# Spreading two weights' maxima by small transfers, and normalising on other engines

**Profiler page.** The page is one execution under the profiler, slowest core; times in us unless marked ns, Lnnn a source line. Parts: engine busy times, 40 slices in busy tenths (PEclk is TensorE's granted clock), DMA queues, the critical chain, the costliest instruction groups (busy, mean ns, idle before and its releaser), DMA issues.

```text
span 563.5 us, 12006 instructions
## 1 busy us (share of the span) xinstructions
PE 555.2 (99%) x4484; PEld 435.6 (77%) x4484; DVE 435.2 (77%) x742; ACT 297.2 (53%) x570; POOL 234.1 (42%) x214
## 2 busy tenths in 40 slices
PE   9999999999999999999999999999999999999997
PEld 5899988666666666666566668888888888888886
DVE  2446789799785878878776889899887889785656
ACT  1345667555864526554346555756555466545442
POOL 2657982277520034423586633346223252231002
PEclk9999999999999999999999999999999999999999
DMA  7999893000055448996385561324931627435302
GB/s 243 340 371 369 316 346 86 2 20 1 19 80 182 173 128 227 238 262 198 113 252 148 99 208 53 126 71 114 216 131 67 206 85 204 111 126 169 114 1 76
DMA packets 83962, 88.65 MB, mean 157 GB/s; under 512 B 39994, under 2 KB 66370, under 8 KB 83268
## 3 DMA queue, kind: packets, MB, share of 16 engines
q1 hardware_dynamic: 81556, 83.14, 49.7%
q10 hardware_dynamic: 1872, 3.21, 1.6%
q0 software_dynamic: 480, 1.57, 0.9%
HBM read 65.09 MB, written 13.64 MB: 140 GB/s over the span
## 4 chain that ended last, share of the span: by engine, by line
PE 84%; DVE 11%; issue 2%; DMA 2%; ACT 1%; SPq 0%; POOL 0%; DVEq 0%; ACTq 0%; POOLq 0%
PE bank L818 34%; PE bank L921 19%; PE bank L839 16%; PE bank L617 3%; PE bank L587 2%; PE bank L628 2%; PE bank L694 2%; DMA arena<-w 2%; DVE arena L1731 1%; PE bank L638 1%; DVE arena L1662 1%; PE bank L600 1%; DVE arena L1477 1%; PE bank L762 1%; PE bank L945 1%
## 5 line engine op out<-in xcount | busy, mean ns | idle before, releaser
L818 PE MATMUL bank<-arena 128*128 128x256 f16 x2016 | 255.6, 273 | 1.5 <-DVE arena L1785 0.5
L818 PEld LDWEIGHTS bank<-arena 128*128 128x128 f16 x2016 | 196.1, 98 | 52.3 <-DVE arena L1785 1.5
L839 PE MATMUL bank<-arena 128*128 128x512 f16 x576 | 143.9, 379 | 0.1
L921 PE MATMUL bank<-arena 128*128 128x256 f16 x966 | 120.3, 273 | 0.0
L921 PEld LDWEIGHTS bank<-arena 128*128 128x128 f16 x966 | 94.5, 98 | 10.9
L839 PEld LDWEIGHTS bank<-arena 128*128 128x128 f16 x576 | 56.1, 98 | 43.3 <-issue 0.4
L2258 POOL TENSOR_TENSOR arena<-arena 128x256 f32<-128x256 f32 x23 | 20.9, 909 | 135.0 <-DVE arena L1889 129.7
L1863 DVE TENSOR_TENSOR arena<-arena 128x512 f16<-128x512 f32 (+1 forms) x70 | 55.2, 841 | 18.6 <-ACT arena L1290 18.6
L1210 ACT ACTIVATE arena<-arena 128x512 f16<-128x512 f32 x48 | 30.2, 629 | 46.4 <-DVE arena L1785 43.7
L1290 ACT ACTIVATE arena<-arena 128x512 f16<-128x512 f32 (+1 forms) x94 | 50.2, 572 | 1.8 <-DVE arena L1878 1.6
L1731 DVE SCALAR_TENSOR_TENSOR arena<-arena 128x512 f16<-128x512 f32 x48 | 36.0, 750 | 14.4 <-ACT arena L1210 14.4
(11 more groups left out here) (149 smaller groups left out, 818.3 us busy)
## 6 DMA issues: line engine op xcount, KB each, us to landing
arena<-fold_dram SPq DMA_DIRECT2D x24, 896.0 KB, 4.7
arena<-w SPq DMA_DIRECT2D x48, 256.0 KB, 5.7
arena<-w SPq DMA_DIRECT2D x24, 512.0 KB, 6.0
arena<-attn SPq DMA_DIRECT2D x15, 512.0 KB, 6.1
fold_dram<-arena SPq DMA_DIRECT2D x8, 896.0 KB, 4.9
arena<-attn SPq DMA_DIRECT2D x4, 1024.0 KB, 9.6
out<-arena SPq DMA_DIRECT2D x12, 256.0 KB, 5.8
x_near<-arena ACTq DMA_DIRECT2D x6, 256.0 KB, 6.1
```

Source lines behind the costliest of these rows:

```text
L818: last = nc.tensor.matmul(bank_, wst[:, i, wx, w, kt, :], xs[s % 2][:, x, ux, :, kt, :], start=not started and k == 0, stop=k == 5, skip_g ...
L839: last = nc.tensor.matmul(ops[t][:], hT[n % 2][:, half, hx, t * P:(t + 1) * P], wdn[:, i, wx, half * DM:(half + 1) * DM], start=first and ...
L921: last = nc.tensor.matmul(acc[q][:, HT * t:HT * t + HT], block_[:, P * t:P * t + P], wd2[:, m % 4, wx, SHARE_W[q], :], start=i == 0 and t ...
```

**Old kernel.**

- time, median of 3 runs: 564.3 us (563.59 to 565.47)
- the profiled execution: 565.33 us, span 563.5 us
- PE (TensorE matmul) busy: 555.2 us, 99%
- DVE (VectorE) busy: 435.2 us, 77%
- ACT (ScalarE) busy: 297.2 us, 53%
- POOL (GpSimd) busy: 234.1 us, 42%
- DVE in the chain that ended last: 11%
- PE in the chain that ended last: 84%
- PE stopped before L818 (the first network product), whole run: 1.5 us
- GpSimd's multiplication by the norm's weights, L2139: 12 of them, median 1716 ns
- VectorE's normalising, L1696: 19 of them, median 543 ns

**Computes.**

```python
def _moe_ref(x, w_ch1, w_ch2):
    X = np.fft.fft(np.fft.fft(x, axis=1), axis=2)
    u = x + np.real(X).astype(np.float32)
    mu = np.mean(u, axis=-1, keepdims=True)
    var = np.mean((u - mu) ** 2, axis=-1, keepdims=True)
    un = (u - mu) / np.sqrt(var + 1e-06)
    return (u + np.maximum(un @ w_ch1, 0.0) @ w_ch2).astype(np.float32)

def _moe2_ref(x, g_ln, w_ch1, w_ch2):
    mu = np.mean(x, axis=-1, keepdims=True)
    var = np.mean((x - mu) ** 2, axis=-1, keepdims=True)
    xn = (x - mu) / np.sqrt(var + 1e-06) * g_ln
    return (x + np.maximum(xn @ w_ch1, 0.0) @ w_ch2).astype(np.float32)
# batch 2, sequence 768, d_model 512, hidden 2048, all float32
```

**Change tried.** The third and fourth weight's maxima (and the norm's weights') no longer go through TensorE. ScalarE's queue writes the per-partition maxima to DRAM and reads them back as one row spread over all partitions (`send_maxima`, `fetch_maxima`); VectorE reduces that row (`all_maxima`). From stage 3 on ScalarE normalises (`normal`, a multiply-add with `shift` and `rs`) and VectorE multiplies by the norm's weights (`gain`). The scale of the norm's weights, the standard deviation and row scale of stage 4, and `out_scale(1)` stand at other places in the order.

```diff
--- before.py
+++ after.py
@@ -83,6 +83,7 @@
 W4_CHUNK = dict(zip(range(11, 19), range(SLOTS)))
 W3_CHUNK = {20: (0,), 21: (1,), 22: (2,), 23: (3, 4), 24: (5,), 26: (6,), 27: (7,)}
 SCALE_ORDER = (0, 1, 4, 2, 3)
+NORMAL = {GROUPS: {1: (0, 1), 4: (2, 3)}, GROUPS + 1: {3: (0, 1), 4: (2, 3)}}
 X_HI = {5: (0,), 6: (2, 3), 7: (5, 6)}, {5: (1,), 6: (4,)}
 X_FLIP = {5: (0,), 6: (1, 2, 3), 7: (4, 5, 6)}
 Q4, Q1, Q5, Q7, Q6, Q2, Q3 = range(7)
@@ -223,6 +224,7 @@
         raw4 = [part(177 * KB, SLOT), part(g2_at, SLOT)]
         sum4, spread4 = ring[0], part16(96 * KB, 2, 7, HT)
         raw3, sum3 = [raw4[0], ring[1], raw4[1]], [ring[0], ring[2], ring[3]]
+        spread_tops = part(181 * KB, 2 * P)
         loose, raw_max = part16(177 * KB, SLOT), ring[1]
         sum1 = [part((24 + 4 * c) * KB, SLOT) for c in range(6)] + raw4
         corner, corner16 = part(138 * KB, HT), part16(139 * KB, 2, HT)
@@ -238,6 +240,7 @@
         powrow_bank, kcol_bank = bank[4], bank[5]
 
         pow_dram = nc.dram_tensor("pow_dram", [H, PITCH], F32).ap()
+        tops_dram = nc.dram_tensor("tops_dram", [2, 2 * P], F32).ap()
         fold_dram = nc.dram_tensor("fold_dram", [SLOTS, P, 2 * 7 * HT], F16).ap()
         x_near, x_far = ([nc.dram_tensor(f"x_{name}{b}", [S // 2, DM], F32).ap() for b in range(B)]
                          for name in ("near", "far"))
@@ -256,6 +259,7 @@
         w_chunk_in = [[sem(f"w{m}_in{c}") for c in range(SLOTS)] for m in range(2)]
         fold_in, wmax_in = w_chunk_in[0][0:4], w_chunk_in[0][4:8]
         w3_in, w4_in, w3max_in = w_chunk_in[1][0:3], w_chunk_in[1][3:5], w_chunk_in[1][5]
+        tops_out, tops_in = w_chunk_in[1][6:8]
         zeroed, st_mul, ex_done = sem("zeroed"), sem("st_mul"), sem("ex_done")
         qd_done, kd_done = sem("qd_done"), sem("kd_done")
         qk_done, mask_done, kv_done, pv_done = sem("qk_done"), sem("mask_done"), sem("kv_done"), sem("pv_done")
@@ -333,12 +337,6 @@
 
         def tiles2(v):
             return v.rearrange("p (t n) -> p t n", t=2)
-
-        def turns(hi):
-            return {3: 4, 5: 3}.get(hi, hi)
-
-        def scales(hi):
-            return {3: 5, 5: 4}.get(hi, hi)
 
         def flips(s, n):
 
@@ -784,12 +782,12 @@
 
             def spread_rows(lo, hi, to=spare):
 
-                pe.wait_ge(wmax_done, scales(hi))
+                pe.wait_ge(wmax_done, hi)
                 nc.tensor.matmul(to[0:hi - lo, 384:512], wmax[:, lo:hi], ident, start=True, stop=True).then_inc(row_done, 1)
 
             def spread_back(lo, hi, to=spare):
 
-                pe.wait_ge(top_done, scales(hi))
+                pe.wait_ge(top_done, hi)
                 nc.tensor.matmul(to[:, 300:300 + hi - lo], ones[0:hi - lo, :], wtop[0:hi - lo, 0:hi - lo],
                                  start=True, stop=True).then_inc(wb_done, 1)
 
@@ -874,10 +872,6 @@
                     down(n - 1, 1, 1)
                 pe.wait_ge(p7_out, n + 1)
                 product(n, seventh[:, 0:HT], A22, T4, True, p4_done)
-                if n == TOPS4:
-                    spread_rows(3, 5)
-                if n == TOPS3:
-                    spread_rows(2, 3)
                 if before:
                     down(n - 1, 1, 2)
                 pe.wait_ge(u2_out, n + 1)
@@ -889,10 +883,6 @@
                     down(n - 1, 1, 3)
                     down(n - 1, 0, 0)
                     down(n - 1, 0, 1)
-                if n == TOPS4:
-                    spread_back(3, 5)
-                if n == TOPS3:
-                    spread_back(2, 3)
                 pe.wait_ge(z22_out, n + 1)
                 product(n, a, S4, B22, True, p3_done)
                 if before:
@@ -1119,6 +1109,21 @@
                 nc.scalar.activation(loose, ring[c % 4], ACT.Abs,
                                      accum_out=wmax_chunks[:, 3, c:c + 1]).then_inc(mag_done[2], 1)
 
+            def send_maxima(k):
+
+                lo, n = ((3, 2), (2, 1))[k]
+                act.wait_ge(wmax_done, 4 + k)
+                act.dma_start(tops_dram[k, 0:n * P].rearrange("(p m) -> p m", m=n), wmax[:, lo:lo + n]).then_inc(tops_out, 16)
+
+            def fetch_maxima(k):
+
+                n = (2, 1)[k]
+                act.wait_ge(tops_out, 32 + 16 * k)
+                if k == 1:
+                    act.wait_ge(wall_done, 4)
+                act.dma_start(spread_tops[:, 0:n * P], bass.AP(tops_dram.tensor, 2 * P * k, [[0, P], [1, n * P]])
+                              ).then_inc(tops_in, 16)
+
             def y_columns(f):
 
                 b, par, sin, dc = f // 8, f // 4 % 2, f // 2 % 2, f % 2
@@ -1188,9 +1193,11 @@
 
             def normal(s, tiles):
 
-                act.wait_ge(shift_done, s + 1)
+                act.wait_ge(shift_done, s + 1 - (s > 2))
+                if s > 2:
+                    act.wait_ge(xl_done, 7 * s)
                 for t in tiles:
-                    nc.scalar.activation(un32[t] if s == 0 else un[:, t, :], U[:, NT * s + t, :], ACT.Identity, bias=shift[:, t:t + 1],
+                    nc.scalar.activation(un32[t] if s == 0 else un[:, t, :], U[:, NT * (s % GROUPS) + t, :], ACT.Identity, bias=shift[:, t:t + 1],
                                          scale=rs[:, t:t + 1]).then_inc(un_done, 1)
 
             def hidden_hi(n, half):
@@ -1233,9 +1240,15 @@
                     q_rows(4)
                 for c in LARGEST4_ACT.get(n, ((),) * 3)[0]:
                     largest_magnitude(c)
+                if n == TOPS4:
+                    send_maxima(0)
+                if n == TOPS3:
+                    fetch_maxima(1)
                 if prep is not None:
                     if (s, i) in ((1, 2), (2, 1)):
                         deviation(prep)
+                    if n == SEVEN - 1:
+                        deviation(GROUPS + 1)
                     for k in X_FIRST[late].get(i, ()):
                         x_hi(prep, k)
                 act.wait_ge(p6_done, n + 1)
@@ -1243,6 +1256,8 @@
                 nc.scalar.activation(u2, a, ACT.Copy, scale=H_SCALE).then_inc(u2_out, 1)
                 if n == 3:
                     deviation(1)
+                if n == TOPS4:
+                    fetch_maxima(0)
                 if prep is not None and s != GROUPS:
                     for k in X_SECOND[late].get(i, ()):
                         x_hi(prep, k)
@@ -1251,6 +1266,8 @@
                 for c in W3_CHUNK.get(n, ()):
                     up_hi(1, c)
                 hidden_hi(n, 1)
+                if n == TOPS3 - 1:
+                    send_maxima(1)
                 if n in W4_CHUNK:
                     seven_hi(W4_CHUNK[n])
                 if n == 4:
@@ -1271,6 +1288,10 @@
                 hidden_hi(n, 0)
                 if n == 4:
                     normal(1, (2, 3))
+                if (s, i) == (2, 1):
+                    normal(3, (0, 1))
+                if (s, i) == (2, 2):
+                    normal(3, (2, 3))
                 for c in LARGEST4_ACT.get(n, ((),) * 3)[2]:
                     largest_magnitude(c)
 
@@ -1321,9 +1342,11 @@
                 nc.scalar.activation(c2, both[:], ACT.Copy, scale=H_SCALE2).then_inc(copy_out, 1)
                 for c in W3_CHUNK.get(n, ()):
                     up_hi(1, c, (0,))
-                if prep is not None and i == 2:
+                if i == 1 and s == GROUPS + 1:
                     deviation(prep)
                 if prep is not None:
+                    if i in NORMAL[s]:
+                        normal(prep, NORMAL[s][i])
                     for k in X_HI[0].get(i, ()):
                         x_hi(prep, k)
                 act.wait_ge(round_done, 4 * m + 3)
@@ -1492,9 +1515,9 @@
             def tops(lo, hi, frm=spare):
 
                 n = hi - lo
-                dve.wait_ge(row_done, turns(hi))
+                dve.wait_ge(row_done, hi)
                 nc.vector.tensor_reduce(top[0:n, :], frm[0:n, 384:512], AX.X, ALU.max).then_inc(og_done, 1)
-                dve.wait_ge(og_done, turns(hi))
+                dve.wait_ge(og_done, hi)
                 nc.vector.tensor_scalar(wtop[0:n, 0:n], ident[0:n, 0:n], top[0:n, 0:1], None,
                                         ALU.mult).then_inc(top_done, n)
 
@@ -1521,8 +1544,15 @@
 
             def walls(lo, hi, frm=spare):
 
-                dve.wait_ge(wb_done, turns(hi))
+                dve.wait_ge(wb_done, hi)
                 nc.vector.tensor_copy(wall[:, lo:hi], frm[:, 300:300 + hi - lo]).then_inc(wall_done, hi - lo)
+
+            def all_maxima(k):
+
+                lo, n = ((3, 2), (2, 1))[k]
+                dve.wait_ge(tops_in, 32 + 16 * k)
+                nc.vector.tensor_reduce(wall[:, lo:lo + n], spread_tops[:, 0:n * P].rearrange("p (q m) -> p m q", m=n),
+                                        AX.X, ALU.max).then_inc(wall_done, n)
 
             def power_of_two(m):
 
@@ -1584,7 +1614,7 @@
                 other = winv[:, 1:2]
                 if m == 1:
```

(65 more changed lines are left out.)

**After the run.** The kernel needs nearly the same time, 0.40% more.

The changed kernel takes 566.4 us (median of 20 runs, 563.97 to 568.66) beside 564.36 us for the kernel before (20 runs, 562.52 to 566.11). The ratio is 1.0040, 95% interval 1.0027 to 1.0054: slower by about 2 us, where 562.0 us had been forecast.

What follows compares the result with a forecast made beforehand. TensorE, busy for 99% of the span, was taken to bound the kernel. From 564.3 us, 1.5 us for the four products and 0.8 us for its stops were subtracted, giving 562.0 us, range 560.8 to 563.8.

Steps and rivals of the forecast that it cites:

- Removing the four small products: Four fp32 products spreading the third and fourth weight's maxima: 4 x 0.31 us plus a 0.28 us stop, about 1.5 us.
- The two stops of TensorE: TensorE's waits for VectorE, 0.54 us at 212.3 us and 0.46 us at 388.0 us: 0.8 of these 1.0 us counted.
- Small transfers "whose landing has several us of slack": The added small transfers lie beside the path, their landing having several us of slack; no cost in the sum.
- The way to the slower side: ScalarE or VectorE waits for a late small transfer, TensorE starves at two places: 567 us; slower by over 0.3%: 0.07.

**Why the prediction was wrong.**

**The cause.** The change made the kernel 2 us slower because it writes 128 single maxima, 4 bytes from each partition, to DRAM while large transfers are near. In the changed kernel's profile that write of 0.5 KB took 9.7 us to land. ScalarE, which works in order, stood 4.5 us before the copy that TensorE needed, and TensorE stopped for 2.1 us. A write for which nobody waits did harm too: added alone to a kernel without any spreading of the maxima, it moved the landing of the large write behind it from 5.0 to 7.8 us, ScalarE waited 2.13 us for that, and TensorE 1.13 us for ScalarE. With the second write made of pieces of 512 B, each in a place of its own, it landed in 1.8 us, and the kernel took 0.9984 of the time before (interval 0.9963 to 1.0006) in place of 1.0040 (1.0027 to 1.0054). Whether it is the size of the pieces or that all 128 go into the same 512 bytes of DRAM, no run tells. The Trainium skill, "DMA: Bandwidth & Descriptors", section "Specifications", says that below 512 B a transfer becomes a read-modify-write in the DMA engine, and its section "Why small descriptors are slow (HBM only)", on the bandwidth that small pieces cost, says that transfers inside SBUF are spared that penalty. The traces go the same way, with 9.7 us for 4 B pieces to DRAM, 1.8 us for 512 B pieces and 2.0 us for 4 B pieces into SBUF in pair 17; neither section gives a time for such a write, and no trace shows the read-modify-write itself.

**Removing the four small products was worth 1.5 us: right.** It was read from the distance of the neighbouring matmuls, four times 0.31 us and a stop of 0.28 us. Two kernels that differ in nothing but the spreading, one with the products and one with neither products nor transfers, took 0.9973 and 0.9943 of the time before, 1.7 us apart. Each is good to 0.2%, so this agrees with 1.5 us without fixing it closely.

**The two stops of TensorE were worth 0.8 us: right in kind, at the low end in size.** With the maxima through TensorE and only the normalising moved, both stops were gone (0.54 us at 212 us, 0.46 us at 388 us), and the kernel took 0.9973 of the time before: 1.5 us, interval 0.3 to 2.7 us. In the changed kernel itself only the second one went. The first came back, 0.63 us long, a pair behind ScalarE's wait of 5.7 us for the first write in pair 10, which had kept VectorE idle for 3.05 us; that the one led to the other is likely and not shown. Together the two gains were forecast at 2.3 us; without any spreading and with the normalising moved 3.2 us were measured. This part of the sum was not what failed.

**Small transfers "whose landing has several us of slack": this step failed.** The prediction put them beside the path, at zero in its sum. It was written without a landing time for such a write. The only landings at hand were those of bulk transfers, 4.7 to 6.1 us in the page before (9.6 us for those of 1 MB); even these would have given up to 12 us for a write and a read one behind the other, more than the 9.8 us of a pair. The second write was issued at 268.3 us and TensorE ran out of work at 276.8 us. From the landing to TensorE's next product ScalarE needs 0.9 us more, for issuing the read and for its copy, so the slack was 7.6 us. The landing took 9.7 us, and the difference is the stop of 2.1 us. A stretch at half clock behind it cost another 1.6 us in this execution. The kernel without any transfer and without the products took 0.9943 of the time before and the changed one 1.0040: the transfers cost 0.97%, or 5.5 us, against a term of zero in the sum. Of this, 3.2 us went with larger pieces in the second write alone. That is more than the whole miss of 4.4 us (562.0 us forecast, 566.4 us measured).

**The way to the slower side was named, but with the wrong reason.** The prediction had it as ScalarE waiting for a small transfer that is "late behind the large weight loads", at 567 us. The wait came, and the time was close to that, but TensorE ran out of work at only one of the two places named, pair 18; in pair 10 it did not stop while ScalarE waited. And the loads were not what held the write in pair 17: the DMA engines moved nothing from 270 to 272 us while it was under way. There it was the other way about, the small write held the large one. That also explains why moving the wait was not enough. With the second read back at the end of pair 18 the kernel took 1.0012 of the time before, and with the wait for the second write left out 1.0017, against 1.0040 for the change. The Trainium skill, "DMA: Bandwidth & Descriptors", section "Queues, rings and completion order", describes a reason why transfers of another queue land late: the completion count of a transfer lands only after every earlier write of the same DMA engine, across its queues. The traces fit this in pair 10. In four profiles a load issued 0.07 to 0.08 us after the small write landed within 0.2 us of it, after 4.9 to 5.3 us, and VectorE waited 4.5 to 4.9 us; in the other profiles, where the small write was issued behind that load or not at all, it landed after 3.1 to 4.5 us and VectorE waited 2.0 to 3.3 us. In pair 18 it is not the whole reason: in the changed kernel the large write landed at 281.0 us, 3.0 us after the small one, although 5.0 us from its issue, at 277.9 us, would have been no later than the small one's 278.0. What held it that much longer stays open.

**What stays open.** Between the kernel with only the second write made of large pieces (0.9984) and the one with both reads and no write (0.9942) lie 2.4 us. By the profiles they belong to pair 10: the former has stops of TensorE of 0.60 and 1.99 us there and none in pairs 18 and 19, the latter none at these places. Waiting is not needed for them. With the first write alone, for which no engine waits, VectorE waited 4.69 us for a load in place of 2.16 and TensorE stopped for 1.75 us. Between 190 and 213 us the profiles of all eight kernels with that write to DRAM hold stops of TensorE of 0.6 to 2.6 us in sum, those of the nine without it 0 to 0.54 us. But the time of the kernel with that write alone, 0.9955, is too near to 0.9943 to be told apart. Its profile may be one of the worse executions: whether a load is issued a little before or behind the write differs from profile to profile. How often it falls behind, and what ScalarE's wait adds, is not shown.

**What to carry to other kernels.**

The landing times of the second write did not go by its bytes (0.5 KB took 9.7 us, 64 KB took 1.8 us) but by how and where the pieces were written. Before an in-order engine is made to wait for a small one, measure the landing at that very place, and look at what other transfers are issued in its time, since they can pay for it although nothing waits for the small one. Where a column must be turned into a row by DMA, keep it in SBUF: through a row of SBUF the same change took 562.21 us (0.9965 of the time before, interval 0.9947 to 0.9983). The simpler version, maxima through TensorE and only the normalising moved, took 0.9973 (0.9952 to 0.9995), and the two can't be told apart. In this kernel, bound by one engine to 99%, four tiny products were worth some 1.7 us, and one new stop of 2.1 us was more than that: moving work off the bound engine pays only if its result is back long before it is needed.

**What the runs showed of the hardware.**

- A write of 128 pieces of 4 B to 512 bytes of DRAM took 7.1 to 9.7 us in seven kernels; in the changed one the DMA engines moved nothing in four of the windows of one microsecond under it (270 to 273 and 276 to 277 us). 128 pieces of 8 B took 4.8 to 6.1 us in eight kernels, among bulk loads.
- Other transfers were late with it. A load of 256 KB issued 0.07 to 0.08 us after the small write landed within 0.2 us of it in four kernels; the large write issued behind the write of 4 B pieces took 6.8 to 8.1 us in six, in place of 5.0 to 6.2.
- VectorE's two splits of a weight chunk took 2.29 and 2.02 us while GpSimd multiplied in SBUF, 1.28 and 1.01 us while it did not.
- A stop of TensorE of 2.10 us was followed by some 3.4 us at a granted clock of 0.50 (279.9 to 283.3 us), although one of 2.96 us at about the same place of another kernel was not: its windows stay at 1.00. The same nine matmuls took 3.73 us in place of 2.11.
- A stop that the profile calls "issue" was a real wait: the copy that released it had started 0.46 us before TensorE went on.

```profile
core 0: us, PE busy (x) PEld busy (x) DVE busy (x) ACT busy (x) POOL busy (x), PEclk, DMA share, GB/s
283.00:284.00 1.00, 0.47 (x5) 0.45 (x6) 1.00 (x2) 0.89 (x3) 1.00 (x1) 1.00 0.54 156
284.00:286.00 2.00, 2.00 (x18) 1.51 (x16) 2.00 (x2) 0.83 (x3) 1.04 (x2) 1.00 0.03 8
```

These are windows of the kernel with the small transfers alone, the stop of 2.96 us ending at 283.5 us: the granted clock, third value from the right, stays at 1.00.
